# Expert stage with its second products five chunks behind the first, and a seven-chunk ring

## The chip, the cores and the metric

One core of one Trainium2 chip runs the whole program. The metric is the device time in microseconds (us) of one execution; the time before is the median of three executions.

## The reference, cut to what matters

The program runs three layers on 3072 tokens of 384 values each: a recurrent attention (the delta rule) over 4 batches and 8 heads, a dense feed-forward layer with SiLU, and a mixture of eight experts. The change concerns the last layer alone:

```python
skip_score = x @ w_skip
do_compute = skip_score > 0
out = x.copy()
xc = x[do_compute]
logits = xc @ w_gate
e_idx = np.argmax(logits, axis=1)
probs = softmax(logits)                      # over the 8 experts
gate_w = probs[np.arange(len(xc)), e_idx]
for e in range(E):                           # E = 8
    mask = e_idx == e
    h = np.maximum(xc[mask] @ w1[e], 0.0)    # 384 -> 1024
    y[mask] = gate_w[mask, None] * (h @ w2[e])   # 1024 -> 384
out[do_compute] = xc + y
```

A token goes to one expert, or to none, in which case it is copied.

## The kernel before, in words

The attention and the dense layer take the first 750 us or so. Each token row, with its logits, is stored in a table in HBM (`x_table`), and the number of the token in a list for its expert (`id_table`). Then comes the expert stage (`one(e, i, more)`, one such function for each engine, called by `experts`). Its loop goes over tiles of 256 tokens (G2); with these inputs each of the eight experts has one tile, so that there are eight passes, called tiles 0 to 7 here. Everything is computed with float32 values split in a high and a low part, so that a product of two matrices takes three matmuls: high by high, high by low, low by high.

**TensorE** (lines 885 to 908). The 1024 inner values of an expert are eight chunks (M2 = 8) of 128. The first product of chunk n is 9 matmuls of 256 columns (helper `three`, lines 811 to 813), into one of the two PSUM banks `up_ps[n % 2]`. The second product of chunk d is 6 matmuls of 384 columns (lines 905 to 907), accumulated over the chunks in `down_ps`. Before, the second product runs two chunks behind the first: up 0, up 1, up 2, down 0, up 3, down 1, ..., up 7, down 5, and then the turning of the next tile's rows: `transposes(t + 1, 0)` (three transposes, line 873), down 6, `transposes(t + 1, 1)`, down 7. Up n waits (`eh_lo_ready`) until VectorE has read chunk n - 2 from its bank. The turning waits for `xg_gathered`, the landing of the gathered rows of the next tile. The next tile begins once VectorE has written `xt_lo` for both halves (`xgt_lo`). Matmuls are issued in the order written, so that nothing behind a waiting one goes ahead.

**ScalarE** (lines 1005 to 1029). For each chunk it writes `h_hi` (ReLU, line 1009) and then turns a piece of the weights of the next expert into its high part (`split`, line 917, seven pieces per tile: three of 1024 columns, four of 768), in chunks 1 to 7. After chunk 1 it copies the gathered rows (`xg`), after chunk 3 it takes the exponentials for the gate. `xt_parts` (high part of the turned rows) closes the tile.

**VectorE** (lines 1304 to 1327). For each chunk it writes `h_lo` (line 1307), which releases the bank, and then the low part of the same piece of weights (`split`, line 1258). At the tile's end: the gate, `xt_lo` (line 1295), and y (line 1325), which needs the last second product (`edown_done`).

**GpSimd** (lines 630 to 653) works in order: hold until ScalarE has copied the rows; gather the rows of tile t + 1 (two indirect DMAs, line 618); hold until they have landed; copy the numbers and load those of tile t + 2 (line 613); hold for y of tile t; scatter it to `out` (two indirect DMAs, line 649); hold until it is stored; copy the numbers (line 653). So the gather for tile t + 1 is issued after the scatter of y of tile t - 1. Each hold is a tiny operation behind a wait (line 563). **SyncE** loads the pieces of weights of the expert after next, each once VectorE has split the one before it in the same buffer (line 528).

h_hi and h_lo are rings of RING = 4 chunks. ScalarE waits for second product n - 4 before it overwrites a place.

Of the kernel before, what the change touches and what calls it, by code (L numbers as in the profile page):

```python
# [13 lines left out]
ACT = mybir.ActivationFunctionType  # L14
# [10 lines left out]
def program(nc, kq, kv, beta, w_in, w_out, w_skip, w_gate, w1, w2, out, B):  # L25
    T = kq.shape[0]
    C = P
    NC = T // B
    DM, F = w_in.shape
# [7 lines left out]
    KD = DM // P  # L37
    M1 = F // P
    M2 = FE // P
# [3 lines left out]
    G2 = 2 * P  # L43
# [9 lines left out]
    with ExitStack() as ctx:  # L53
        def sb(name, shape, dt=F32):
            return ctx.enter_context(nc.sbuf_tensor(name, shape, dt))
# [51 lines left out]
        w_hi = [sb(f"w_hi{i}", [P, WN], F32R) for i in range(2)]  # L107
        w_lo = [sb(f"w_lo{i}", [P, WN], F32R) for i in range(2)]
        xt_hi = [sb(f"xt_hi{i}", [P, KD, G2], F32R) for i in range(2)]
        xt_lo = [sb(f"xt_lo{i}", [P, KD, G2], F32R) for i in range(2)]  # L110
        h_raw = [sb(f"h_raw{i}", [P, G2]) for i in range(2)]
        RING = 4
        h_hi = sb("h_hi", [P, RING, G2], F32R)
        h_lo = sb("h_lo", [P, RING, G2], F32R)
# [61 lines left out]
        up_ps = [psum[:, g, :] for g in range(2)]  # L176
        down_ps = [psum[:, 2 + g, :] for g in range(2)]
# [30 lines left out]
        def sem2(name):  # L208
# [33 lines left out]
        eup_done, eh_hi_ready, eh_lo_ready, edown_done, y_ready = map(  # L242
            sem, ("eup_done", "eh_hi_ready", "eh_lo_ready", "edown_done", "y_ready"))
# [18 lines left out]
        def f32(x):  # L262
            return x.bitcast(F32)
# [157 lines left out]
        def expert_bounds(eng, e):  # L421
            first = eng.value_load(ends[0:1, bass.ds(e, 1)], min_val=0, max_val=MAXT)  # L422
            last = eng.value_load(ends[0:1, bass.ds(e + 1, 1)], min_val=1, max_val=MAXT)  # L423
            return first, last

        def experts(eng, one):
# [5 lines left out]
            for i in range(2):  # L432
                one(E - 2 + i, i, i == 0)

        EN = len(EPIECES)
        assert EN == len(e_stage) and EN == M2 - 1

        @block.sync
        def _(sp):
# [78 lines left out]
            def expert_weights(e, i, split):  # L518

                for n in range(EN):  # L520
                    if split is not None:
# [18 lines left out]
            with sp.Fori(0, E // 2 - 1) as pair:  # L540
                for i in range(2):
                    last = sp.value_load(ends[0:1, bass.ds(pair * 2 + i + 1, 1)], min_val=1, max_val=MAXT)
                    expert_weights(pair * 2 + i + 2, i, last * EN)
            sp.wait_ge(out_stored, 16 * NP)
# [115 lines left out]
        def _(pe):  # L660
            m, tr = nc.tensor.matmul, nc.tensor.transpose
# [208 lines left out]
            def transposes(t, a):  # L870
                pe.wait_ge(xg_gathered, t * 32 + 32)
                for x in range(KD):
                    last = tr(up_ps[a][:, C * x:C * x + C], xg_in[a][:, C * x:C * x + C], ident[:, :])
                last.then_inc(xgt_ps[a], 1)
# [4 lines left out]
            def one(e, i, more):  # L879
                first, last_t = expert_bounds(pe, e)  # L880
                with pe.Fori(first, last_t) as t:

                    pe.wait_ge(ew_split, (t if more else first) * EN + EN)
                    for a in range(2):
                        pe.wait_ge(xgt_lo[a], t + 1)
                    for n in range(M2 + 2):
                        if n < M2:
                            if n >= 2:
                                pe.wait_ge(eh_lo_ready, t * M2 + n - 1)
                            for x in range(KD):  # L890
                                w = slice(FE * x + P * n, FE * x + P * n + P)
                                last = three(up_ps[n % 2][:, 0:G2], w_hi[i][:, w], w_lo[i][:, w], xt_hi[0][:, x, :], xt_lo[0][:, x, :],
                                             x == 0, x == KD - 1)
                            last.then_inc(eup_done, 1)
                        if n >= 2:
                            d = n - 2
                            pe.wait_ge(eh_lo_ready, t * M2 + d + 1)
                            if d == 0:
                                pe.wait_ge(y_ready, t + 1)
                            if n >= M2:  # L900
                                transposes(t + 1, n - M2)
                            w = slice(W2_AT + DM * d, W2_AT + DM * d + DM)
                            for a in range(2):
                                rows, r = slice(C * a, C * a + C), d % RING
                                m(down_ps[a][:, 0:DM], h_hi[:, r, rows], w_hi[i][:, w], start=d == 0, stop=False)
                                m(down_ps[a][:, 0:DM], h_hi[:, r, rows], w_lo[i][:, w], start=False, stop=False)
                                last = m(down_ps[a][:, 0:DM], h_lo[:, r, rows], w_hi[i][:, w], start=False, stop=d == M2 - 1)
                            last.then_inc(edown_done, 1)

            experts(pe, one)  # L910

        @block.scalar
        def _(act):
            a_ = nc.scalar
# [82 lines left out]

            for x in range(EARLY, EN):
                split(0, 0, x)
            xt_parts(0)  # L1000

            def one(e, i, more):
                first, last_t = expert_bounds(act, e)
                with act.Fori(first, last_t) as t:
                    for n in range(M2):
                        act.wait_ge(eup_done, t * M2 + n + 1)
                        if n >= RING:
                            act.wait_ge(edown_done, t * M2 + n - RING + 1)
                        a_.activation(h_hi[:, n % RING, :], up_ps[n % 2][:, 0:G2], ACT.Relu).then_inc(eh_hi_ready, 1)
                        if more and n:  # L1010
                            split(e + 1, 1 - i, n - 1)
                        if n == 1:

                            act.wait_ge(y_ready, t + 1)
                            act.wait_ge(xg_gathered, t * 32 + 32)
                            for a in range(2):
                                last = cp(xg[a], xg_in[a])
                            last.then_inc(xg_copied, 1)
                        if n == 3:
                            act.wait_ge(gate_top, t + 1)  # L1020
                            for a in range(2):
                                last = a_.activation(e_exp[a], xg[a][:, DM:XW], ACT.Exp, bias=top[:, a:a + 1], accum_out=esum[:, a:a + 1])
                            last.then_inc(gate_exp, 1)
                    xt_parts(t + 1)
# [4 lines left out]
        def _(dve):  # L1029
            d = nc.vector  # L1030
# [19 lines left out]
            for r in range(TURN):  # L1050
                d.tensor_scalar(seen[:, r, 0:C], column, token_of[:, r:r + 1], None, ALU.is_gt)
                last = d.tensor_scalar(seen[:, r, C:2 * C], firsts, token_of[:, r:r + 1], None, ALU.is_gt)
# [216 lines left out]
            n = [0]  # L1269
# [27 lines left out]

            for x in range(EARLY, EN):
                split(0, x, 0)
            xt_parts(0)  # L1300

            def one(e, i, more):
                first, last_t = expert_bounds(dve, e)
                with dve.Fori(first, last_t) as t:
                    for x in range(M2):
                        dve.wait_ge(eh_hi_ready, t * M2 + x + 1)
                        d.scalar_tensor_tensor(h_lo[:, x % RING, :], up_ps[x % 2][:, 0:G2], 0.0, f32(h_hi[:, x % RING, :]),
                                               ALU.max, ALU.subtract).then_inc(eh_lo_ready, 1)
                        if x == 2:
                            dve.wait_ge(xg_copied, t + 1)  # L1310
                            for a in range(2):
                                last = d.tensor_reduce(top[:, a:a + 1], xg[a][:, DM:XW], AX.X, ALU.max, negate=True)
                            last.then_inc(gate_top, 1)
                        if more and x:
                            split(1 - i, x - 1, t * EN + EN)
                    dve.wait_ge(gate_exp, t + 1)
                    d.tensor_scalar(gate, esum, 1e-9, None, ALU.add).then_inc(gate_step, 1)
                    dve.wait_ge(gate_step, t + 1)
                    d.reciprocal(gate, gate).then_inc(gate_ready, 1)
                    xt_parts(t + 1)  # L1320
                    dve.wait_ge(ids_copied, t + 1)
                    dve.wait_ge(gate_ready, t + 1)
                    dve.wait_ge(edown_done, t * M2 + M2)
                    for a in range(2):
                        last = d.scalar_tensor_tensor(y_sb[a], down_ps[a][:, 0:DM], gate[:, a:a + 1], xg[a][:, 0:DM],
                                                      ALU.mult, ALU.add)
                    last.then_inc(y_ready, 1)
# [46 lines left out]
```

## Time and profile before

| what | value |
|---|---|
| median of 3 executions | 940.16 us (938.89 to 942.01) |
| the profiled execution's own time | 942.28 us |
| its span in the profile | 940.6 us |
| TensorE busy, share of the span | 871.7 us, 93% |
| VectorE, ScalarE, GpSimd busy | 61%, 35%, 11% |
| mean granted TensorE clock | 0.973 of full speed |

A busy TensorE is counted from each matmul's start to its modelled end, and matmuls overlap, so that the spacing of their starts tells more than the busy time. PEld is the load of a matmul's stationary operand. Times in a timeline are us from the start of the span.

### The profile page before, as it was taken

What the parts mean: (1) busy time and instruction counts of PE and PEld (TensorE: products, weight loads), DVE (VectorE), ACT (ScalarE), POOL (GpSimd) and SP (SyncE); (2) the same over time, 40 slices, a digit from 0 to 9 for tenths busy, and PEclk for the clock granted to TensorE, in tenths of its full rate; (3) what the DMA queues carried; (4) which work ended last, traced back from release to release, by engine and by line L of the source; (5) the groups of instructions that cost most, each with busy time, mean ns of one, the idle gap of its engine ahead of it and who ended that gap; (6) DMA issues with size and microseconds to landing.
All of it is one profiled execution on the core that took longest, in us unless ns stands there. A gap on an engine that the chain in (4) does not pass through costs nothing.

```text
span 940.6 us, 29303 instructions
## 1 busy us (share of the span) xinstructions
PE 871.7 (93%) x12390; PEld 767.3 (82%) x12391; DVE 576.5 (61%) x1499; ACT 331.2 (35%) x779; POOL 107.6 (11%) x254
## 2 busy tenths in 40 slices
PE   5999699999999999999999999999999829999994
PEld 3587588888888888888888888888889829898894
DVE  6856674667647776477764777544431445776661
ACT  3711232233232332333222333323333415666551
POOL 1000000010100101000010100001010122454442
PEclk9999799999999999999999999999999959999997
DMA  7521111121312013220122212012014027566510
GB/s 258 166 64 41 42 40 47 41 76 41 98 43 67 32 41 97 64 75 2 55 83 64 75 33 66 20 40 75 2 36 151 18 77 253 189 213 203 186 40 13
DMA packets 45785, 75.94 MB, mean 81 GB/s; under 512 B 5530, under 2 KB 34664, under 8 KB 45664
## 3 DMA queue, kind: packets, MB, share of 16 engines
q1 hardware_dynamic: 42400, 69.53, 22.8%
q0 software_dynamic: 3264, 4.65, 1.6%
q8 instruction: 94, 1.54, 0.7%
q14 instruction: 27, 0.22, 0.1%
HBM read 63.50 MB, written 12.79 MB: 81 GB/s over the span
## 4 chain that ended last, share of the span: by engine, by line
issue 77%; DMA 11%; POOL 6%; PE 3%; POOLq 2%; ACT 0%; SPq 0%
DMA id_table<-token,slot 5%; DMA kq_t<-x_table,ids_all 4%; POOL idle L563 2%; PE psum L798 2%; POOL id_table L602 1%; POOL out L649 1%; POOL kq_t L618 1%; DMA bp<-moe_w_in 1%; DMA id_table<-x_sb 1%; POOL ids_all L613 1%; PE psum L799 0%; POOLq L422 0%; POOLq L423 0%; DMA kd<-kq 0%; POOLq L623 0%
## 5 line engine op out<-in xcount | busy, mean ns | idle before, releaser
L811 PE MATMUL psum<-xt_hi,w_hi 128*128 128x256 f32 x768 | 230.7, 300 | 3.6 <-DVE xt_lo L1295 2.7
L964 ACT ACTIVATE h_raw<-psum 128x256 f32<-128x256 f32 x192 | 73.6, 383 | 419.3 <-PE psum L813 417.1
L812 PE MATMUL psum<-xt_lo,w_hi 128*128 128x256 f32 x768 | 217.4, 283 | 0.0
L813 PE MATMUL psum<-xt_hi,w_lo 128*128 128x256 f32 x768 | 217.2, 283 | 0.0
L1195 DVE TENSOR_TENSOR h_lo<-h_raw,h_hi 128x256 fp32r<-128x256 f32 x192 | 81.4, 424 | 161.0 <-ACT h_hi L965 154.1
L811 PEld LDWEIGHTS psum<-xt_hi,w_hi 128*128 128x128 f32 x768 | 145.8, 190 | 14.6 <-issue 4.3
L813 PEld LDWEIGHTS psum<-xt_hi,w_lo 128*128 128x128 f32 x768 | 146.7, 191 | 0.0
L812 PEld LDWEIGHTS psum<-xt_lo,w_hi 128*128 128x128 f32 x768 | 146.5, 191 | 0.0
L835 PE MATMUL psum<-w_hi,h_hi 128*128 128x384 f32 x384 | 142.6, 371 | 1.0 <-DVE h_lo L1195 1.0
L837 PE MATMUL psum<-w_hi,h_lo 128*128 128x384 f32 x384 | 129.6, 338 | 0.0
L836 PE MATMUL psum<-w_lo,h_hi 128*128 128x384 f32 x384 | 129.2, 336 | 0.0
L563 POOL TENSOR_TENSOR idle<-half 1x1 f32<-1x1 f32 x104 | 32.7, 324 | 752.0 <-DVE slot L1252 638.4
L1134 DVE SCALAR_TENSOR_TENSOR bp<-psum,gamma,seen 128x256 f32<-128x256 f32 x192 | 79.7, 478 | 36.5 <-PE psum L715 36.5
L1167 DVE TENSOR_TENSOR rest_sb<-kv_t,psum 128x384 f32<-128x384 f32 x92 | 50.9, 553 | 48.0 <-PE psum L753 38.1
L835 PEld LDWEIGHTS psum<-w_hi,h_hi 128*128 128x128 f32 x384 | 72.5, 189 | 8.4 <-DVE h_lo L1195 2.3
L836 PEld LDWEIGHTS psum<-w_lo,h_hi 128*128 128x128 f32 x384 | 72.8, 190 | 0.0
L965 ACT ACTIVATE h_hi<-psum 128x256 fp32r<-128x256 f32 x192 | 72.8, 379 | 0.0
L837 PEld LDWEIGHTS psum<-w_hi,h_lo 128*128 128x128 f32 x384 | 72.4, 188 | 0.0
L1155 DVE TENSOR_TENSOR inv<-inv,outer 128x30 f32<-128x30 f32 (+9 forms) x180 | 59.8, 332 | 6.2
L1152 DVE TENSOR_TENSOR outer<-low,inv 128x30 f32<-128x30 f32 (+9 forms) x180 | 58.9, 327 | 5.1 <-issue 2.4
L917 ACT ACTIVATE w_hi<-bp 128x768 fp32r<-128x768 f32 (+1 forms) x62 | 58.0, 943 | 10.5 <-DMA bp<-moe_w_in 9.7
L1258 DVE TENSOR_TENSOR w_lo<-bp,w_hi 128x1024 fp32r<-128x1024 f32 (+1 forms) x48 | 52.3, 1096 | 13.0 <-ACT w_hi L917 12.5
(172 smaller groups left out, 1242.9 us busy)
## 6 DMA issues: line engine op xcount, KB each, us to landing
kq_t<-kq SPq DMA_DIRECT2D x24, 512.0 KB
bp<-moe_w SPq DMA_DIRECT2D x24, 512.0 KB, 3.7
kv_t<-kv SPq DMA_DIRECT2D x24, 384.0 KB, 3.4
bp<-moe_w SPq DMA_DIRECT2D x24, 384.0 KB, 4.9
kd<-kq SPq DMA_DIRECT2D x22, 256.0 KB, 3.6
x_table<-x_sb SPq DMA_DIRECT2D x12, 392.0 KB, 3.4
out<-x_sb SPq DMA_DIRECT2D x12, 384.0 KB, 2.8
bp<-moe_w_in SPq DMA_DIRECT2D x6, 512.0 KB, 7.1
```

What stands on the lines that cost most here:

```text
L811: m(out, hi, x_hi, start=first, stop=False)
L812: m(out, hi, x_lo, start=False, stop=False)
L813: return m(out, lo, x_hi, start=False, stop=last)
L835: m(down_ps[a][:, 0:DM], h_hi[:, r, rows], w_hi[1][:, w], start=i == 0, stop=False)
L836: m(down_ps[a][:, 0:DM], h_hi[:, r, rows], w_lo[1][:, w], start=False, stop=False)
L837: last = m(down_ps[a][:, 0:DM], h_lo[:, r, rows], w_hi[1][:, w], start=False, stop=i == M1 - 1)
L964: a_.activation(h_raw[i % 2][:, :], up_ps[i % 2][:, 0:G2], ACT.Silu)
L965: a_.activation(h_hi[:, i % RING, :], up_ps[i % 2][:, 0:G2], ACT.Silu).then_inc(h_hi_ready, 1)
L1134: d.scalar_tensor_tensor(bp[t % NB][:, h, :], gram_ps(t, h), gamma[quad(t)][:, at:at + 1], seen[:, h // 2, :], ALU.mult, ALU.mult).then_in ...
L1152: d.tensor_tensor(step, low[:, k + 1:Q, k:k + 1].to_broadcast(size), inv[:, k:k + 1, 0:k].to_broadcast(size), ALU.mult).then_inc(lane_step, 1)
L1155: d.tensor_tensor(inv[:, k + 1:Q, 0:k], inv[:, k + 1:Q, 0:k], step, ALU.add).then_inc(lane_step, 1)
L1195: d.tensor_tensor(h_lo[:, i % RING, :], h_raw[i % 2][:, :], f32(h_hi[:, i % RING, :]), ALU.subtract).then_inc(h_lo_ready, 1)
```

## The change

The second product goes from two chunks behind to five. The turning of the next tile's rows, which stood before down 6 and down 7, now stands before down 4 and down 5. The rings of h get seven places; the three more are the tiles `xt_hi[1]` and `xt_lo[1]`, which the dense layer used and the expert stage did not. TensorE's order becomes: up 0 to up 4, up 5, down 0, up 6, down 1, up 7, down 2, down 3, turning 0, down 4, turning 1, down 5, down 6, down 7. The number of matmuls and of every other instruction stays.

```diff
+        LAG = 5
+        ERING = RING + KD
+        assert LAG + 2 <= ERING < M2
+
+        def eh(parts, n):
+            own, other = parts
+            r = n % ERING
+            return own[:, r, :] if r < RING else other[1][:, r - RING, :]
+
+        E_HI, E_LO = (h_hi, xt_hi), (h_lo, xt_lo)
...
-                    for n in range(M2 + 2):
+                    for n in range(M2 + LAG):
                         if n < M2:
                             if n >= 2:
                                 pe.wait_ge(eh_lo_ready, t * M2 + n - 1)
...
-                        if n >= 2:
-                            d = n - 2
+                        if n >= LAG:
+                            d = n - LAG
                             pe.wait_ge(eh_lo_ready, t * M2 + d + 1)
                             if d == 0:
                                 pe.wait_ge(y_ready, t + 1)
-                            if n >= M2:
-                                transposes(t + 1, n - M2)
+                            if n in (M2 + 1, M2 + 2):
+                                a = n - M2 - 1
+                                pe.wait_ge(eh_lo_ready, t * M2 + M2 - 1 + a)
+                                transposes(t + 1, a)
...
-                                rows, r = slice(C * a, C * a + C), d % RING
-                                m(down_ps[a][:, 0:DM], h_hi[:, r, rows], w_hi[i][:, w], start=d == 0, stop=False)
+                                rows = slice(C * a, C * a + C)
+                                m(down_ps[a][:, 0:DM], eh(E_HI, d)[:, rows], w_hi[i][:, w], start=d == 0, stop=False)
...
-                        if n >= RING:
-                            act.wait_ge(edown_done, t * M2 + n - RING + 1)
-                        a_.activation(h_hi[:, n % RING, :], up_ps[n % 2][:, 0:G2], ACT.Relu).then_inc(eh_hi_ready, 1)
+                        if n >= ERING:
+                            act.wait_ge(edown_done, t * M2 + n - ERING + 1)
+                        a_.activation(eh(E_HI, n), up_ps[n % 2][:, 0:G2], ACT.Relu).then_inc(eh_hi_ready, 1)
...
-                        d.scalar_tensor_tensor(h_lo[:, x % RING, :], up_ps[x % 2][:, 0:G2], 0.0, f32(h_hi[:, x % RING, :]),
+                        d.scalar_tensor_tensor(eh(E_LO, x), up_ps[x % 2][:, 0:G2], 0.0, f32(eh(E_HI, x)),
                                                ALU.max, ALU.subtract).then_inc(eh_lo_ready, 1)
```

## Rows read from the trace of the kernel before

**Rows 1.** The page: busy us of each engine over the whole span.
```profile
PE 871.7 (93%) x12390; PEld 767.3 (82%) x12391; DVE 576.5 (61%) x1499; ACT 331.2 (35%) x779; POOL 107.6 (11%) x254
```

**Rows 2.** Stage table, 840 to 860 us: busy, clock, DMA share, GB/s.
```profile
840.00:860.00 20.00, 18.64 (x129) 17.79 (x129) 14.11 (x24) 12.72 (x26) 9.50 (x17) 1.00 0.60 194
```

**Rows 3.** Waits, 778 to 930 us: total us, times, longest us.
```profile
PE psum L873 <- DMA kq_t<-x_table,ids_all: 2.8, 4, 0.9
...
PE psum L811 <- DVE xt_lo L1295: 1.5, 7, 0.2
...
PE psum L811 <- DVE h_lo L1307: 0.9, 2, 0.5
```

**Rows 4.** Timeline, TensorE: first matmul of tiles 0, 1, 3, 4, 6, 7.
```profile
775.65 0.55 PE L811 MATMUL psum<-xt_hi,w_hi 128*128 128x256 f32 x1 [1.26 <-DVE xt_lo L1295]
...
795.85 0.35 PE L811 MATMUL psum<-xt_hi,w_hi 128*128 128x256 f32 x1 [0.19 <-DVE xt_lo L1295]
...
833.95 0.36 PE L811 MATMUL psum<-xt_hi,w_hi 128*128 128x256 f32 x1 [0.20 <-DVE xt_lo L1295]
...
853.07 0.35 PE L811 MATMUL psum<-xt_hi,w_hi 128*128 128x256 f32 x1 [0.22 <-DVE xt_lo L1295]
...
891.55 0.36 PE L811 MATMUL psum<-xt_hi,w_hi 128*128 128x256 f32 x1 [0.21 <-DVE xt_lo L1295]
...
909.71 0.36 PE L811 MATMUL psum<-xt_hi,w_hi 128*128 128x256 f32 x1 [0.21 <-DVE xt_lo L1295]
```

**Rows 5.** Timeline, TensorE, tile 3: blocks of a chunk, turning, last second product.
```profile
837.37 0.34 PE L905 MATMUL psum<-w_hi,h_hi 128*128 128x384 f32 x1
...
838.41 0.28 PE L811 MATMUL psum<-xt_hi,w_hi 128*128 128x256 f32 x1
...
839.48 0.34 PE L905 MATMUL psum<-w_hi,h_hi 128*128 128x384 f32 x1
...
848.81 0.34 PE L907 MATMUL psum<-w_hi,h_lo 128*128 128x384 f32 x1
849.86 0.55 PE L873 MATMUL psum<-ident,kq_t 128*128 128x128 f32 x3 [0.72 <-DMA kq_t<-x_table,ids_all]
850.16 0.42 PE L905 MATMUL psum<-w_hi,h_hi 128*128 128x384 f32 x1
...
852.51 0.34 PE L907 MATMUL psum<-w_hi,h_lo 128*128 128x384 f32 x1
```

**Rows 6.** Timeline, VectorE and ScalarE, tiles 0, 3 and 6.
```profile
784.44 0.42 DVE L1307 SCALAR_TENSOR_TENSOR h_lo<-psum,h_hi 128x256 fp32r<-128x256 f32 x1
...
838.87 0.42 DVE L1307 SCALAR_TENSOR_TENSOR h_lo<-psum,h_hi 128x256 fp32r<-128x256 f32 x1
...
839.68 0.39 ACT L1009 ACTIVATE h_hi<-psum 128x256 fp32r<-128x256 f32 x1
...
839.78 1.23 DVE L1258 TENSOR_TENSOR w_lo<-bp,w_hi 128x1024 fp32r<-128x1024 f32 x1 [0.36 <-ACT w_hi L917]
840.93 0.42 DVE L1307 SCALAR_TENSOR_TENSOR h_lo<-psum,h_hi 128x256 fp32r<-128x256 f32 x1
...
898.53 0.42 DVE L1307 SCALAR_TENSOR_TENSOR h_lo<-psum,h_hi 128x256 fp32r<-128x256 f32 x1
```

**Rows 7.** Timeline, GpSimd, end of tile 2 and all of tile 3.
```profile
830.46 0.33 POOL L563 TENSOR_TENSOR idle<-half 1x1 f32<-1x1 f32 x2 [3.47 <-DMA kq_t<-x_table,ids_all]
...
835.13 0.18 POOL L563 TENSOR_TENSOR idle<-half 1x1 f32<-1x1 f32 x1 [2.30 <-DVE kv_t L1325]
...
839.82 1.23 POOL L563 TENSOR_TENSOR idle<-half 1x1 f32<-1x1 f32 x1 [1.56 <-DMA out<-kv_t,ids_all]
...
842.97 1.06 POOL L618 DMA_INDIRECT kq_t<-x_table,ids_all  x1 [0.15 <-issue]
...
849.89 0.54 POOL L563 TENSOR_TENSOR idle<-half 1x1 f32<-1x1 f32 x2 [4.54 <-DMA kq_t<-x_table,ids_all]
```

**Rows 8.** Stage table, 846 to 848 us, columns as in rows 2.
```profile
846.00:848.00 2.00, 2.00 (x16) 2.00 (x16) 1.27 (x3) 1.12 (x2) 0.00 (x0) 1.00 0.99 331
```

More of the change, by code:

```diff
@@ L899, in one @@
                                 pe.wait_ge(y_ready, t + 1)
-                            if n >= M2:
-                                transposes(t + 1, n - M2)
+                            if n in (M2 + 1, M2 + 2):
+                                a = n - M2 - 1
+                                pe.wait_ge(eh_lo_ready, t * M2 + M2 - 1 + a)
+                                transposes(t + 1, a)
                             w = slice(W2_AT + DM * d, W2_AT + DM * d + DM)
                             for a in range(2):
-                                rows, r = slice(C * a, C * a + C), d % RING
-                                m(down_ps[a][:, 0:DM], h_hi[:, r, rows], w_hi[i][:, w], start=d == 0, stop=False)
-                                m(down_ps[a][:, 0:DM], h_hi[:, r, rows], w_lo[i][:, w], start=False, stop=False)
-                                last = m(down_ps[a][:, 0:DM], h_lo[:, r, rows], w_hi[i][:, w], start=False, stop=d == M2 - 1)
+                                rows = slice(C * a, C * a + C)
+                                m(down_ps[a][:, 0:DM], eh(E_HI, d)[:, rows], w_hi[i][:, w], start=d == 0, stop=False)
+                                m(down_ps[a][:, 0:DM], eh(E_HI, d)[:, rows], w_lo[i][:, w], start=False, stop=False)
+                                last = m(down_ps[a][:, 0:DM], eh(E_LO, d)[:, rows], w_hi[i][:, w], start=False, stop=d == M2 - 1)
                             last.then_inc(edown_done, 1)
```

## The prediction, made before the changed kernel ran

> **What bounds the kernel now.** I read the page's busy times first: TensorE is busy for 93% of the span, more than any other engine [rows 1]. That says where to look, not what the change is worth, since the change touches only the expert stage. So the table of stages came next: between 840 and 860 us TensorE is busy for 18.64 of 20 us at full clock, so some 1.3 us per tile are idle, with the DMA engines at 0.60 [rows 2]. Then the list of waits in the stage, to see whose they are. TensorE waits seven times for x_lo of the next tile, four times for the landing of the gathered rows, twice for h_lo [rows 3]. The column of the longest wait undercounts, because a busy TensorE is drawn to its modelled end. So I went to the starts of the matmuls in the timeline.
>
> Tile 0 begins at 775.65, tile 7 at 909.71 [rows 4]: seven tiles in 134.06 us, 19.15 us each. A first product of a chunk takes 839.48 - 838.41 = 1.07 us, a second 838.41 - 837.37 = 1.04 us [rows 5]. Eight of each are 16.9 us and the two turnings about 0.5 us, so that the work alone would be 17.4 us. What is over is latency. In tile 3 the matmul ahead of the turning starts at 848.81, so that the turning could start 0.17 us later, at 848.98; it starts at 849.86, when the rows land [rows 5]. The next tile starts at 853.07 instead of 852.51 + 0.17 = 852.68: 0.39 us for x_lo, seven times [rows 4, 5].
>
> Who sets the landing? GpSimd, which works in order. In tile 3 it is let go by y of tile 2 at 835.13, scatters it, has it stored at 839.82, issues the gather at 842.97, and has the rows at 849.89 [rows 7]. So a loop goes round once per tile: tile starts, y of the last one is finished, scatter, gather, landing (15.9 us after the start of tile 3), turning, what TensorE has behind the turning, next tile. Where the landing is waited for, **this loop and not TensorE's work is the bound**. It is waited for in four tiles (1, 3, 4, 5) [rows 3]; in tile 2 the rows came at 830.46 [rows 7], a third of a microsecond before their turn.
>
> **The change, part by part.** No instruction is added. What moves is TensorE's order, and two things follow.
>
> First, the turning moves up. Before, one second product stood between the turnings and one behind them. Now two more stand behind: down 4 to down 7. Measured from the first turning to the start of the next tile: before, 852.68 - 849.86 = 2.82 us of work and 0.39 us of waiting, 3.21 in all. After, 2.82 + 2 x 1.04 = 4.90 us of work and no wait, as x_lo was ready 3.2 us after the first turning. The 0.39 us is gained (between 0 and 0.39; I take all of it, since each of these starts follows VectorE by a wait in its row [rows 4]). But the loop is longer by 4.90 - 3.21 = **1.69 us** in every tile whose turning is set by the landing, for the second products that used to fill the time ahead of the landing now come behind it. What is late next: y, finished 0.38 us later after the tile's start, since VectorE used to begin it 0.4 us before the start.
>
> Second, up 3, 4 and 5 now run with nothing between them, and each needs the bank that VectorE gives back two chunks earlier. Up 5 needs h_lo of chunk 3. In tile 3 that is done at 840.93 + 0.42 = 841.35, behind a split of weights of 1.23 us (839.78) and behind h_hi at 839.68 [rows 6]. None of these waited for the down products that move away: ScalarE and VectorE work at their own pace here, with a split for every chunk. So up 5 starts at 841.40, 7.45 us after the tile's start, where five first products take 5.35 us: **2.1 us idle**, in two waits. After it come three ups and four downs, 3 x 1.07 + 4 x 1.04 = 7.39 us (h_lo of the later chunks is ready by then), and TensorE's own order reaches the turning at 848.80, 14.85 us after the start. The landing at 15.9 us is later, so in tiles 1, 3, 4, 5 this idle time is covered by the wait for the rows, and the landing decides.
>
> Tile by tile, as a difference to before:
> - tiles 1, 3, 4, 5: landing unchanged against the tile's start, +1.69 each: 6.8.
> - tile 2: landing 830.46, then 0.04 and 4.90 gives 835.40 against 833.95: +1.45.
> - tile 6 has no loads of weights beside it (there is no expert after next) and did not wait for its rows, so TensorE's own order decides. h_lo of chunk 3 is done at 898.53 + 0.42 = 898.95; 0.05 + 7.39 + 4.90 later is 911.29, against 909.71 [rows 4, 6]: +1.6.
> - tile 0 likewise: 784.44 + 0.42 + 0.05 + 7.39 + 4.90 = 797.20 against 795.85: +1.35.
> - tile 7 splits no weights, so ups 3 to 5 hardly wait, and no tile comes behind: 0.
>
> The sum is **11.2 us**. The ring itself costs nothing: its writes have the same shape, and ScalarE's one remaining wait (chunk 7 for down 0) is met three microseconds early.
>
> Two terms that no row shows. (a) Does the landing stay where it is against the tile's start, though y is 0.38 us later? Storing y ended at 839.82 in tile 3, and the hold behind it took 1.23 us where the others of its kind take 0.18; it ran exactly beside VectorE's split from 839.78 to 841.01 [rows 6, 7]. So GpSimd goes on when that split ends, and the split does not move. I take 0; the other end is 0.38 x 5 = 1.9 us. The Trainium skill says the same as a rule (SBUF — State Buffer, Who interferes with whom): an operation of VectorE on two tensors in SBUF and a GpSimd operation that reads SBUF shut each other out for a whole instruction. By the rule the term is 0, without it 1.9.
>
> (b) Chunks 4 to 6 come to VectorE about 1 us earlier, so three loads of weights of 384 KB are issued some 1 us earlier, into the time in which the rows are on their way. The DMA engines are already at 0.99 there [rows 8]. Between 0 (the gather shares full engines as before) and 1.1 us per tile (the whole shift falls on the gather), over five tiles; nearest is 0, since they are full now, and I take 0.3 per tile, 1.5 us. The Trainium skill (DMA: Bandwidth & Descriptors, Queues, rings and completion order) has each DMA engine take turns between its queues, packet by packet; by it a longer backlog in the queue of the weights would cost the gather nothing, and the sum would be 11.2. No run here shows that by itself.
>
> So **11.2 + 1.5 = 12.7 us more**. The profiled execution's own time is 942.28 us, which would become 955.0. The median of the runs is 940.16, so that I forecast **952.9 us**.
>
> **The rivals.**
> - *The rows land much earlier* than at present, for a reason not in the rows. Then TensorE's own order decides everywhere, 14.85 + 4.90 = 19.75 us per tile. Tiles 1 to 5 took 891.55 - 795.85 = 95.70 us [rows 4] and would take 98.75: 3.05 us, with tiles 0 and 6 6.0 us: **946.2**. Against it: the landing hangs on y, the scatter and full DMA engines, which nothing relieves. 0.10.
> - *Faster: the longer lag takes the latencies out* as it looks on paper. The place is the turning: it pays if it starts less than 19.15 - 4.90 = 14.25 us after the tile's start. That needs rows 1.6 us earlier and up 5 at least 0.6 us earlier than the rows say. If all waits went, the gain would be 7 x 0.39 for x_lo, and as listed 2.8 for the rows and 0.9 for h_lo [rows 3]: 6.4 us, **933.8**. For it: only four tiles of eight wait for rows now. 0.07.
> - *Crowding*: the earlier loads fall on the gather in full and y's delay is passed on: 11.2 + 5.5 + 1.9 = 18.6, and if the 0.39 of the tile's start is overhead and no wait for x_lo, 2.7 more: **958.8 to 961.5**. For it: the 0.99 of rows 8. 0.13.
> - *No change*: early waits and the late turning cancel against the gains. Nothing in the rows gives this; it would take rows about 1.7 us earlier in each tile. 0.04.
> - *The clock falls* to its lower level in one of the new idle times. There are waits of some 0.9 us in 840 to 860 us with the clock at 1.00 [rows 2], and the new ones are about 1 us each, so I leave it inside the crowding case.
>
> **How the numbers follow.** The forecast has 0.66: likeliest 952.9, its own range 950 to 956. To leave out 2 in 10 at most, the range goes down to just above the early rows' 946.2 and up to the lower part of the crowding: 947 to 959. This kernel's measurement can tell 0.3% (2.8 us) from no change. Faster by more: the second rival, 0.07. Within: the no-change case and a sliver of the first, 0.05. Slower by more: the rest, 0.88.
>
> **What would show it.** In the changed profile: TensorE's list of waits has no x_lo, seven to eight times h_lo with some 2 us per tile in ups 4 and 5, and the gathered rows in five tiles, 1 us or so each; tiles 1, 3, 4, 5 begin 20.8 to 21.3 us apart; from the first turning to the next tile 4.9 us; the landing 15.9 to 16.4 us after the tile's start. The prediction is wrong if the landing moves up with the turning, if up 5 starts before 7 us, or if the next tile still waits at its start.

## The result, and the profile after

The changed kernel takes 959.61 us (median of 6 executions, 956.17 to 963.73), against 940.30 us of the kernel before (6 executions, 938.89 to 942.01): a ratio of 1.0203, with a 95% interval of 1.0176 to 1.0230. It is slower, as forecast, but by 19.3 us instead of 12.7, and 0.6 us beyond the upper end of the range. The profiled execution took 957.43 us, with a span of 955.8 us (before: 942.28 and 940.6).

The page of the changed kernel, busy times (answers to [rows 1]). The counts of instructions are those of before; TensorE is drawn as busy for 3.6 us more, and the other 11.6 of the 15.2 us that the span grew are idle time on it.
```profile
PE 875.3 (92%) x12390; PEld 769.6 (81%) x12391; DVE 574.3 (60%) x1499; ACT 330.4 (35%) x779; POOL 104.4 (11%) x254
```

Waits of TensorE in the changed kernel, 790 to 945 us (total us, times, longest; answers to [rows 3]):
```profile
PE psum L824 <- DVE h_lo L1322: 8.6, 16, 0.9
PE psum L886 <- DMA kq_t<-x_table,ids_all: 7.2, 5, 2.1
```
The seven waits for x_lo are gone. In their place stand 16 waits for h_lo instead of 2 (the prediction had expected seven or eight), and the gathered rows are waited for in five tiles instead of four, 7.2 us instead of 2.8.

Timeline of TensorE, tile 3 of the changed kernel, which begins at 839.04 (answers to [rows 4, 5]). The bracket at the end of a row is the idle time before it, and what ended it:
```profile
839.04 0.28 PE L824 MATMUL psum<-xt_hi,w_hi 128*128 128x256 f32 x1
...
841.59 0.39 PE L824 MATMUL psum<-xt_hi,w_hi 128*128 128x256 f32 x1 [0.24 <-DVE h_lo L1322]
...
844.39 0.39 PE L824 MATMUL psum<-xt_hi,w_hi 128*128 128x256 f32 x1 [0.38 <-DVE h_lo L1322]
...
846.42 0.39 PE L824 MATMUL psum<-xt_hi,w_hi 128*128 128x256 f32 x1 [0.69 <-DVE h_lo L1322]
...
856.21 0.55 PE L886 MATMUL psum<-ident,kq_t 128*128 128x128 f32 x3 [2.14 <-DMA kq_t<-x_table,ids_all]
```
Up 2, up 4 and up 5 wait for their bank; up 5 starts 7.38 us after the tile's start (forecast 7.45). Then comes the wait for the rows, 2.1 us, with the turning at 17.17 us after the start (forecast 15.9).

GpSimd in the same tile of the changed kernel (answers to [rows 7]):
```profile
847.99 1.65 POOL L631 DMA_INDIRECT kq_t<-x_table,ids_all  x1 [0.15 <-issue]
849.94 1.02 POOL L631 DMA_INDIRECT kq_t<-x_table,ids_all  x1 [0.30 <-issue]
856.24 0.33 POOL L576 TENSOR_TENSOR idle<-half 1x1 f32<-1x1 f32 x2 [5.28 <-DMA kq_t<-x_table,ids_all]
```
The gather's first half is issued 8.95 us after the tile's start, as before (9.02), although y came 0.38 us later. But it takes 1.65 us instead of 1.06, so that the second half goes out at 10.90 instead of 10.38 (in tiles 2 and 4 it is 0.3 us later); and from there to the landing it is 6.3 us instead of 5.6. SyncE issues the last four loads of weights of tile 3 at 9.69, 11.02, 13.14 and 15.25 us after the tile's start, where before it was 10.03, 12.23, 14.34 and 16.46: three of them 1.2 us earlier, as term (b) had it.

Stage table of the changed kernel, stretches of tile 3 (columns as in rows 2):
```profile
852.00:854.00 2.00, 2.00 (x12) 1.75 (x11) 1.27 (x3) 1.12 (x2) 0.00 (x0) 1.00 0.97 294
854.00:856.00 2.00, 0.07 (x1) 0.00 (x0) 0.37 (x3) 0.00 (x0) 0.00 (x0) 1.00 0.88 276
856.00:858.00 2.00, 1.79 (x10) 1.70 (x11) 0.56 (x1) 0.49 (x1) 0.64 (x4) 0.84 0.49 176
858.00:860.00 2.00, 2.00 (x9) 2.00 (x8) 0.56 (x1) 0.49 (x1) 0.59 (x1) 0.50 0.02 1
```
Behind the wait TensorE's granted clock falls to its lower level, 1.2 GHz, for some 3 us, while four second products stand in line. From the turning to the next tile it takes 6.48 us here, and 4.9 in the tiles without such a fall.

Tile by tile (distance of the starts, us, from the timelines; the forecast is that of the prediction without its 0.3 us per tile for crowding, as the turning of before plus 4.90; the second profile is that of the repeat below):

| tile | before | forecast | first profile | second profile | first turning, before / first / second |
|---|---|---|---|---|---|
| 0 | 20.20 | 21.55 | 21.61 | 21.47 | 17.04 / 16.74 / 16.64 |
| 1 | 19.33 | 21.02 | 20.95 | 21.86 | 16.12 / 16.05 / 16.97 |
| 2 | 18.77 | 20.22 | 22.10 | 21.40 | 15.64 / 17.18 / 16.50 |
| 3 | 19.12 | 20.81 | 23.65 | 24.22 | 15.91 / 17.17 / 17.88 |
| 4 | 19.17 | 20.88 | 21.17 | 23.88 | 15.98 / 16.26 / 17.55 |
| 5 | 19.31 | 21.01 | 20.95 | 21.57 | 16.11 / 16.04 / 16.64 |
| 6 | 18.16 | 19.75 | 19.72 | 19.73 | 15.02 / 14.87 / 14.86 |

### The profile page after: what moved, and what is told of

Read it like the earlier page. It is cut to its first block, busy times and chain, and to the rows that moved or that the text cites. A ratio compares the mean times of both kernels' runs of the same rounds, so it can differ in the third digit from the quotient of the medians.

```text
span 955.8 us, 29279 instructions
## 1 busy us (share of the span) xinstructions
PE 875.3 (92%) x12390; PEld 769.6 (81%) x12391; DVE 574.3 (60%) x1499; ACT 330.4 (35%) x779; POOL 104.4 (11%) x254
## 3 DMA queue, kind: packets, MB, share of 16 engines
q8 instruction: 94, 1.54, 0.7%
## 4 chain that ended last, share of the span: by engine, by line
issue 79%; DMA 10%; POOL 6%; PE 2%; POOLq 2%; ACT 0%; SPq 0%
DMA id_table<-token,slot 5%; DMA kq_t<-x_table,ids_all 4%; PE psum L811 2%; POOL idle L576 2%; POOL id_table L615 1%; POOL out L662 1%; DMA bp<-moe_w_in 1%; POOL ids_all L626 1%; DMA id_table<-x_sb 0%; PE psum L812 0%; DMA kd<-kq 0%; POOLq L422 0%; POOLq L423 0%; POOLq L636 0%; POOL kq_t L631 0%
## 5 line engine op out<-in xcount | busy, mean ns | idle before, releaser
L576 POOL TENSOR_TENSOR idle<-half 1x1 f32<-1x1 f32 x104 | 26.7, 266 | 772.0 <-DVE slot L1267 638.9
L932 ACT ACTIVATE u_sb<-psum 128x384 f32<-128x384 f32 x96 | 47.6, 496 | 35.6 <-PE psum L755 35.6
```

Source lines behind the costliest of these rows:

```text
L932: return a_.activation(out, in_, ACT.Copy, scale=scale)
```

## The experiments

Theory 1 is that of the prediction: the bound is the loop through y, scatter, gather, landing and what stands behind the turning. Theory 2, the rival, puts the loss down to the idle time in ups 3 to 5 alone. Theory 3 adds that the earlier loads of weights delay the landing, theory 4 that the clock falls. All ratios are to the kernel before, measured beside each change on the same chip; its median there was 940.8 to 942.5 us. A ratio is that of the means, with its 95% interval, and can differ by some 0.1% from that of the medians.

**Turnings back at the end, lag five.**
```diff
-                            if n in (M2 + 1, M2 + 2):
-                                a = n - M2 - 1
+                            if n in (M2 + LAG - 2, M2 + LAG - 1):
+                                a = n - M2 - LAG + 2
```


> The changed kernel, with the turnings back before down 6 and down 7; the lag stays at five. Theory 1 (the loop: the time from the first turning to the next tile is part of the loop through y, scatter and gather): behind the first turning come 2.82 us of work and 0.39 us of x_lo again instead of 4.90. TensorE's own order reaches the turning at 14.85 + 2.09 = 16.9 us, later than most landings (16.1 to 17.2), so tiles take some 20.2 us: about 949 us at a median like that of before, 9 or 10 us faster than the changed kernel. Theory 2 (the idle time in ups 3 to 5 alone makes the loss, 2.1 us in each of seven tiles): the place of the turning does not matter, about 959 us, or more by the 0.39 us.

Measured: 952.70 us, ratio 1.0114 (1.0078 to 1.0151), about 3 us more than theory 1 said. TensorE's waits, 790 to 925 us:
```profile
PE psum L824 <- DVE h_lo L1322: 8.4, 13, 0.8
```
No wait for rows is in the list. Tiles 1 to 5 take 20.14 to 20.24 us, the turning at 17.02 to 17.05, so that TensorE's own order decides, as theory 1 has it. (Tile 6 takes 1.5 us more: the clock falls behind its two waits for h_lo.) GpSimd is let go by y at 1.17 us after the start instead of 1.54, and the wait in up 2 is gone in tiles 1, 3, 5 and 6; in tiles 2 and 4, in which ScalarE loads a table, it is 0.4 us shorter. The place of the turning alone is worth 0.9% of the 2.0%; theory 2 falls as the sole cause, since it gives the place no price.

**Gather ahead of the wait for the store, lag five.** GpSimd issues the gather, and only then waits until the scatter of y has landed. (Besides the lines shown, the numbers of the first rows are loaded and counted differently ahead of the loop.)
```diff
                     gather(t + 1)
 
+                    hold(y_stored, t * 32 + 32)
+                    g.tensor_copy(ids, ids_next).then_inc(ids_copied, 1)
+
                     hold(xg_gathered, t * 32 + 64)
...
-                    hold(y_stored, t * 32 + 32)
-                    g.tensor_copy(ids, ids_next).then_inc(ids_copied, 1)
```


> The changed kernel, with GpSimd issuing the gather of the next rows before it waits for y to be stored, not behind. Theory 1 (the loop): the gather is issued at about 5.5 us after the tile's start instead of 9.0, the rows land by 13 us, the turning waits for no rows any more, and every tile takes TensorE's own 14.85 + 4.90 = 19.75 us: about 946 us. Theory 2 (idle time in ups 3 to 5 alone): TensorE already runs its own order, and nothing changes, 959 us. Theory 3 (the earlier loads of weights crowd the rows): the rows leave before the loads are under way and land even sooner, as in theory 1, but a tile keeps some wait.

Measured: 947.19 us, ratio 1.0058 (1.0037 to 1.0079). GpSimd in tile 1, which begins at 795.71:
```profile
801.16 1.05 POOL L631 DMA_INDIRECT kq_t<-x_table,ids_all  x1 [0.17 <-issue]
...
807.94 0.92 POOL L576 TENSOR_TENSOR idle<-half 1x1 f32<-1x1 f32 x2 [3.56 <-DMA kq_t<-x_table,ids_all]
```
The gather is issued 5.45 us after the tile's start instead of 8.95 and has landed at 12.23. TensorE's waits in this kernel:
```profile
PE psum L828 <- DVE h_lo L1326: 8.6, 16, 0.9
```
No wait for rows is left, and the waits for h_lo are the same 8.6 us. Tiles 1 to 6 take 19.72 to 19.92 us, against 19.75 worked out for TensorE's own order. So the earlier gather takes back seven tenths of the loss (2.03% to 0.58%). That is not the loop's share of what the change costs, as the same edit makes the kernel before faster too (next but one). Between the two kernels with the gather first the loss is 11.5 us: 947.19 against 935.70, some 1.6 us per tile in tiles 1, 3, 5 and 6. With the loop open the waits for h_lo set the price; with the loop closed the landing does.

**Splits of weights later, lag five.**
```diff
+        SPLIT_AT = {3: (0,), 4: (1,), 5: (2,), 6: (3,), 7: (4, 5, 6)}
...
-                        if more and n:
-                            split(e + 1, 1 - i, n - 1)
+                        for x in SPLIT_AT.get(n, ()) if more else ():
+                            split(e + 1, 1 - i, x)
```
(VectorE in the same way.)

> The changed kernel, with ScalarE's and VectorE's splits of weights behind chunks 3, 4, 5, 6, 7, 7, 7 instead of 1 to 7, so that ups 3 to 5 find their banks free. Theory 1 (the loop): the idle time in ups 3 to 5 goes, but in the tiles with a landing to wait for it only moves to the turning. Tiles 0 and 6 gain 2.1 us each, the others nothing while the landing stays at 16 to 17 us; the loads of weights start some 2 us later, which can make the landing earlier by up to 1 us per tile: 950 to 956 us. Theory 2 (idle time in ups 3 to 5 alone): seven tiles gain 2.1 us each, 944 us or less.

Measured: 970.11 us, ratio 1.0308 (1.0285 to 1.0332), slower than either theory said. Timeline of TensorE, tile 2, and the stage table around it:
```profile
837.19 0.90 PE L887 MATMUL psum<-ident,kq_t 128*128 128x128 f32 x3 [4.25 <-DMA kq_t<-x_table,ids_all]
```
```profile
836.00:838.00 2.00, 0.81 (x4) 0.81 (x5) 0.00 (x0) 0.00 (x0) 0.64 (x4) 0.50 1.04 379
838.00:840.00 2.00, 2.00 (x8) 1.90 (x8) 0.56 (x1) 0.49 (x1) 0.59 (x1) 0.50 0.69 246
```
Tiles 0 and 6 gained 1.2 and 1.0 us (20.43 and 18.71 us), half of what theory 1 said. In tiles 1 to 5 the idle time went to the turning, but grew on the way: the DMA engines are full (1.04, 379 GB/s) while the rows land, 16.7 to 18.5 us after the start, and behind or within one wait of 3.2 to 4.25 us instead of three shorter ones the clock comes down in every such tile. From the turning to the next tile it now takes 6.2 to 7.4 us. Against the first profile the five landings are 5.9 us later in all, and the way from the turning to the next tile is 7.0 us longer. What I had missed is that moving the splits moves the loads of weights onto the gather: in tile 3 six of the seven are now issued between 9.5 and 15.5 us after the start, while the rows, issued at 8.7 and 10.6, are on their way. That these later loads made the later landing is read from one profile; no run moved them by themselves here.

**The same gather edit on the kernel before.**

> The kernel before, with GpSimd issuing the gather before it waits for y to be stored. Theory 1 (the loop bounded the kernel before, too, in tiles 1, 3, 4 and 5): the four waits for rows go, tiles take 18.2 us like tile 6: 95.7 us for tiles 1 to 5 become 91 to 92, so about 936 us. Theory 2: the waits for rows before were chance delays of the DMA engines and move elsewhere: 939 to 941 us.

Measured: 935.70 us, ratio 0.9940 (0.9919 to 0.9961): faster than both kernels. The rows have landed at 12.9 to 13.4 us, tiles 1, 3 and 5 take 18.15 to 18.19 us, tiles 2 and 4, in which ScalarE loads a table, 18.78 and 18.73. TensorE's waits:
```profile
PE psum L815 <- DVE xt_lo L1299: 1.4, 7, 0.2
PE psum L815 <- DVE h_lo L1311: 0.9, 2, 0.5
```
Those for the rows are gone, the others stand nearly as in [rows 3] (1.4 us instead of 1.5). So the loop bounded the kernel before, too, in the tiles that waited for rows.

**Lag three, turnings before down 5 and down 6**, with the gather as in the changed kernel:
```diff
-        LAG = 5
+        LAG = 3
...
-                            if n in (M2 + 1, M2 + 2):
-                                a = n - M2 - 1
+                            if n in (M2, M2 + 1):
+                                a = n - M2
```


> The changed kernel with a lag of three instead of five, and the turnings before down 5 and down 6 (the first moment at which chunk 7 has left its bank soon enough). Theory 1 (a tile lasts as long as the landing plus what stands behind the first turning): behind the turning stand three second products, 2.82 + 1.04 = 3.86 us. Up 3 to up 5 have a second product before them and find their banks free, so TensorE's own order reaches the turning at about 13.9 us, and the rows land at 16.0 to 16.5: 20.0 us per tile in tiles 1 to 5, 17.8 in tile 6, in all about +4 us on before: 944 to 946 us. Theory 2 (idle time in ups 3 to 5 alone): none is left and x_lo is hidden, so the kernel is faster than before, 932 to 936 us.

Measured: 950.06 us, ratio 1.0116 (1.0062 to 1.0170), where theory 1 had said 944 to 946. The sharpest refutation of theory 2: x_lo is hidden, the waits for h_lo are down to 2.8 us, and the kernel still loses 1.2%. TensorE's waits, 790 to 925 us:
```profile
PE psum L886 <- DMA kq_t<-x_table,ids_all: 11.6, 5, 2.7
PE psum L824 <- DVE h_lo L1322: 2.8, 6, 0.9
```
Tiles 2 to 5 take 20.80 to 20.96 us: landing at 16.9 to 17.1 plus 3.87. The form of theory 1 held, its landing of 16.0 to 16.5 did not; tile 1 took 22.67, with a fall of the clock.

**Lag three with the gather first.**

> Lag three with the turnings before down 5 and down 6, and GpSimd issuing the gather before it waits for y to be stored. Theory 1: the rows land by 13 us, before the turning's turn at 13.9, x_lo is hidden behind three second products, and no bank is waited for: 17.7 us per tile in tiles 1 to 6, about 0.45 less than in the kernel before with the same gather (18.16): 932 to 933 us, faster than all others. Rival: the landing of 12.9 to 13.4 us and the two tiles in which ScalarE is late by a table load take part of it back: 934 to 935 us.

Measured: 935.34 us, ratio 0.9940 (0.9920 to 0.9959), the same as with lag two. Tiles 1, 3, 5 and 6 take 18.09 to 18.17 us instead of 17.7. The 0.39 us of x_lo are saved at the tile's start and given back in up 2, whose bank comes 0.4 us later, since VectorE writes y later (GpSimd is let go by y at 1.54 us instead of 1.17). The forecast of 932 to 933 was wrong by that wait.

**Loads of weights held until the rows have landed, lag five.**
```diff
                     if split is not None:
                         sp.wait_ge(ew_split, split + n + 1)
+                        if rows is not None and n >= 3:
+                            sp.wait_ge(xg_gathered, rows)
```


> The changed kernel, with SyncE holding back four of the seven loads of weights of each tile (those of 384 KB) until the rows of the next tile have landed. Theory 3 (the earlier loads crowd the rows): the landing comes earlier than 16.1 to 17.2 us in all of tiles 1 to 5, by 1 us or more, and a tile then takes TensorE's own 19.75 us or little more: 946 to 950 us. If the crowding is small (the loads ahead of them fill the DMA engines in any case), the landing stays at 16 us and the time at 955 to 959 us.

Measured: 948.31 us, ratio 1.0091 (1.0062 to 1.0119). GpSimd in tile 3, which begins at 834.85:
```profile
843.79 1.65 POOL L633 DMA_INDIRECT kq_t<-x_table,ids_all  x1 [0.15 <-issue]
845.75 1.02 POOL L633 DMA_INDIRECT kq_t<-x_table,ids_all  x1 [0.30 <-issue]
849.53 0.60 POOL L578 TENSOR_TENSOR idle<-half 1x1 f32<-1x1 f32 x2 [2.76 <-DMA kq_t<-x_table,ids_all]
```
The gather is issued as late as in the changed kernel (10.90 us), but lands 3.8 us behind it instead of 6.3; over the tiles the landing is at 14.3 to 15.0 us and tiles take 19.71 to 19.92, TensorE's own order. The loads of 384 KB themselves land in a median of 3.4 us instead of 5.4. So without the loads beside it even the later issue gives an early landing, and the term that I had sized at 0.3 us hangs on some 2 us of crowding, part of which was there before the change (next run).

**The same on the kernel before.**

> The kernel before, with SyncE holding back the four loads of weights of 384 KB of each tile until the rows have landed. Theory 1 with crowding: the rows land at 14.0 to 14.5 us instead of 15.9, ahead of TensorE's own turn at 15.0 to 15.6, so the waits for rows go and tiles take 18.2 to 18.8 us as with the gather first: 935 to 937 us. If the landing did not hang on the loads, 940 us.

Measured: 936.99 us, ratio 0.9946 (0.9929 to 0.9963). The landing is at 14.0 to 14.5 us in tiles 2 to 5 and at 15.56 in tile 1. It opens the loop as the earlier gather does. With the loads held in both kernels, the five landings of the changed kernel come only 0.6 us later in all than those of the kernel before (one profile each); with the loads as they were it was 3.3 and 6.1 us.

**A filled wait.** Ten matmuls into an unused bank ahead of the first turning, in tiles 0 to 5 (they add to the computation, and nothing reads them):
```diff
+                                if a == 0 and not isinstance(e, int):
+                                    for _ in range(10):
+                                        m(psum[:, 7, 0:G2], w_hi[i][:, 0:P], w_hi[i][:, 0:G2], start=True, stop=True)
                                 transposes(t + 1, a)
```


> The changed kernel, with ten matmuls of 256 columns (1.2 us, into a bank that nothing uses here) ahead of the first turning in tiles 0 to 5, where TensorE would wait for the rows. Theory 4 (the clock falls in some runs after the wait for the rows, and costs 1.6 us or more each time): the wait is filled, the clock stays up in tiles 1 to 5, tile 0 pays 1.2 us: 956 to 958 us, with less spread between runs than 956 to 964. If the clock plays no part: 960 to 961 us.

Measured: 958.79 us (957.19 to 961.73), ratio 1.0204 (1.0174 to 1.0234). In its profile the clock does not fall (0.976 over the span, and 4.9 us behind the turning in every tile), but the rows landed at 16.2 to 17.6 us, later than in the first profile; one profile cannot tell whether by chance or by the edit. The time lies between the two expectations and does not decide: what the clock costs on average stays open. The two profiles of the changed kernel show 1.6 and 2.9 us.

**The changed kernel once more.**

> The changed kernel once more, unaltered, for a second profile and more times. Theory 1 with the terms as the first profile has them: tile 6 takes 19.7 us again, tile 0 21.6, and tiles 1 to 5 the landing (16.1 to 17.5 us, by chance of the DMA engines) plus 4.9, and 1.6 us more wherever the clock falls behind a wait for rows: 956 to 961 us.

Measured: 959.29 us (956.39 to 961.70), ratio 1.0192 (1.0167 to 1.0218). Waits of TensorE, 790 to 945 us:
```profile
PE psum L886 <- DMA kq_t<-x_table,ids_all: 10.0, 5, 2.8
```
The waits for h_lo are the same 8.6 us as in the first profile; those for the rows are 10.0 instead of 7.2. The landings are at 16.5 to 17.9 us, and the clock fell in tiles 3 and 4.

**All three: lag five, gather first, splits later.**

> The changed kernel (lag five) with the gather issued before the wait for the store, and with the splits of weights moved behind chunks 3 to 7. Theory 1: with the gather first the loop is open and TensorE's own order decides; now the idle time in ups 3 to 5 counts, and without it the turning comes at about 13.2 us and a tile takes 18.1 us instead of the 19.7 of the kernel with the gather alone: 935 to 937 us, as against 947. Had the splits cost nothing there either, it would stay at 947; if the landing (12.3 to 12.9 us) comes too late, in between.

Measured: 940.99 us, ratio 0.9982 (0.9965 to 1.0000), where 935 to 937 us were expected. Better than with the gather alone (1.0058), so that with the loop open the waits for h_lo do count. But tiles 1, 3, 5 and 6 take 19.2 us, not 18.1: one wait of 0.8 us is left in up 5, behind an h_hi of chunk 3 that ScalarE began later than its input was there. Why is open.

## Why the prediction was right or wrong

**Right: the bound and the sign.** The landing is part of a loop, and a turning that moves up brings second products into it. From the turning to the next tile it takes 4.9 us in each tile in which the clock stays up, as worked out. Opening the loop (gather first) brought the tiles to 19.72 us and the ratio to 1.0058, where the rival of early rows had 19.75 us and 946.2 us against 940.16, a ratio of 1.0064.

**Right: the idle time in ups 3 to 5**, and that it is covered where the rows are waited for. Tile 6 took 19.72 against 19.75, tile 0 21.61 against 21.55. In detail, 0.4 of the 2.1 us came in up 2 and not behind it, for which y's delay is responsible, as its absence with the turnings late shows: the forecast let y be later and did not ask who waits for VectorE behind it. In the changed kernel that cost nothing; in lag three it was the whole gain.

**Right: y's delay is absorbed** (term a). The gather's first half went out at 8.95 us. The trace agrees here with the Trainium skill's rule (SBUF — State Buffer, Who interferes with whom), by which the prediction had put this term at 0. The first half took 1.65 us instead of 1.06, in the stretch in which VectorE's splits follow each other closely. It took 1.65 us with the turnings late, too, where y was not delayed, so that y's delay is not the cause. Whether the splits are was not tried by itself.

**Wrong: the landing (term b).** The step that failed is "nearest is 0, since they are full now, and I take 0.3 per tile, 1.5 us". Against the turnings of before (15.28 for the landing of tile 2), the five landings came 3.3 us later in the first profile and 6.1 in the second: 0.7 and 1.2 us per tile. Two things were mis-sized. The second half of the gather is issued 0.3 to 0.5 us later, 2.1 us in the five tiles; the prediction had looked only at when the first half goes out. And full engines are no floor: with four loads held the rows land 1.5 to 2.5 us earlier than in the first profile (tiles 1 to 5), so that loads ahead of or beside them cost. How much of the 3.3 us each of the two makes was not tried by itself; that with the loads held in both kernels 0.6 us is left speaks for the loads. The Trainium skill's turn-taking between queues (DMA: Bandwidth & Descriptors, Queues, rings and completion order), by which a longer backlog would cost the gather nothing, does not agree with these runs, at least not as I used it: it says who goes next, not how long the rows take once the loads are there.

**Wrong: the clock.** I left it inside the crowding case and gave it no price, as the waits of 0.9 us before left it at 1.00. The wait for the rows became 2.1 us in tile 3, and the fall behind it cost 6.48 - 4.90 = 1.6 us; in the second profile two falls of 1.4 us each. The two misses together are the excess of the tiles over the forecast of 11.2 us (without the 1.5 us of term b): 3.3 + 1.6 = 4.9 in the first profile (134.06 + 11.2 = 145.3 against 150.15), 6.1 + 2.9 = 9.0 in the second (154.13). The crowding rival, 958.8 to 961.5 with a chance of 0.13, holds the median of 959.61, in part by luck; it had the landing at +1.1 us per tile about right, but made up the rest with the tile's start and y's delay, which both cost nothing, where in the profiles it was the clock.

**The rivals.** Faster and no change had nothing for them: five waits for rows, not four, and longer ones.

## What to carry to other kernels

A step that waits for a transfer belongs as late as its consumer allows if the next transfer hangs on what stands behind it: measure from the landing to the next issue, around the loop, before moving work from the front of the wait to its back. The cure is on the side of the transfer; two small edits to the kernel before were each faster than both kernels: issue the gather ahead of the wait for the store (0.9940), or hold the big loads until the small one on the critical path has landed (0.9946). And removing small waits ahead of a longer one can lose time: with the splits later the five waits of 3.2 to 4.25 us each came with a fall of the clock, while with three shorter ones it fell in one tile of five in the first profile and in two in the second.

## What the runs showed of the hardware that was not expected

A DMA share of 0.97 to 1.04 does not mean that a small transfer's time is fixed: in tile 3 the rows took 6.3 us from the second issue with the loads beside them, 3.8 with four loads held. The granted clock fell behind waits for rows of 2.1 us (tile 3 of the first profile) and of 2.4 and 2.8 us (tiles 4 and 3 of the second), but not behind one of 1.9 us in tile 2 of the first profile, nor behind two of 2.6 us with lag three (tiles 3 and 5, 3.9 us from the turning to the next tile), and in one case (lag five, turnings late, tile 6) behind two waits of 0.7 us for h_lo; the same two waits left it up in tiles 1, 3 and 5. So the length of the last wait does not decide by itself, and the same program shows a fall in one pass and none in the next. Its six times are 7.6 us apart, where six of the kernel before are 3.1; the slowest of them, 963.73 us, has the lowest mean clock, 0.965 against 0.971 to 0.973. The falls can be part of that spread; how large a part is not shown.
